# Attention periods without groups: values in one piece at the end, sums a period later, and an opening spread over more engines

### Which function is being tuned?

```python
scores = (q @ k.T) / sqrt(64);  scores = where(pos_i // 64 >= pos_j // 64, scores, -1e9)
attn = exp(scores - max);  attn = attn / (attn.sum(-1) + 1e-9);  a = attn @ v
x = a.transpose(0, 2, 1, 3).reshape(2304, 512)
h = maximum(maximum(x @ w1, x @ w2), x @ w3);  y = h @ w_out         # 512 -> 768 -> 512
h2 = y @ w_in;  out = (h2 * cos(h2)) @ w_out2                        # 512 -> 2048 -> 512
```

### Which lines change?

In the bare periods the four parts of the values move to the end of TensorE's period. The transpose of the sums works on heads three periods back instead of two and stands behind the maxima of `s1` and `s0`. The load of the inverses of the first pair of the later form (heads 8 and 9) moves one period forward (`inv_soon`), and three of the weight loads one period back or later in it. In the opening q and k of the first two heads are loaded from two engines, the rounding of the second head moves from GpSimd to ScalarE, memsets move between engines or behind the first low parts, one memset is left out, and the fills of TensorE go from 12 to 9.

```diff
--- before.py
+++ after.py
@@ -87,19 +87,20 @@
 
 LAG = {"x1": 1, "x2": 1, "x3": 1, "x4": 1, "vA": 2, "vB": 2, "vC": 2, "vD": 2, "take": 2, "sum": 2, "inv": 3, "inv_out": 3,
        "inv_in": 4, "norm0": 5, "norm1": 4, "norm_high": 4, "norm_low": 4, "split": -1, "load": -1, "load_v": 0, "split_v": 1,
-       "sums": 2, "inverse": 3, "spread": 3, "norm": 3, "high_soon": 3, "low_soon": 3}
+       "sums": 3, "inverse": 3, "spread": 3, "norm": 3, "high_soon": 3, "low_soon": 3, "inv_soon": 3}
 
 
 TURNED = H
 SOON = TURNED - 1
+NEXT = TURNED + 1
 SQUARE = 32
 LAG = {"full": LAG, "bare": LAG}
 PE_PERIOD = {
-    "bare": ["s1", "s0", "x1", "vA", "x2", "s4", "x3", "x4", "vB", "m", "vC", "vD"],
+    "bare": ["s1", "s0", "x1", "x2", "s4", "x3", "x4", "m", "vA", "vB", "vC", "vD"],
     "full": ["vA", "s1", "vB", "s0", "x1", "x2", "vC", "vD", "G1", "x3", "s4", "G3", "x4", "m", "G2"],
 }
 DVE_PERIOD = {
-    "bare": ["s1", "s0", "s4", "inverse", "spread", "norm", "norm_low", "W1", "low_soon", "x1", "x2", "x3", "x4", "W2", "sums"],
+    "bare": ["s1", "s0", "sums", "s4", "inverse", "spread", "norm", "norm_low", "W1", "W2", "low_soon"],
     "full": ["s0", "inv", "norm1", "norm0", "x1", "s1", "norm_low", "G1", "x2", "s4", "x3", "G3", "W1", "G2",
              "x4", "W2"],
     "end": ["inv", "G1", "norm1", "norm0", "norm_low", "G3", "G2"],
@@ -115,7 +116,7 @@
 }
 SP_PERIOD = {
     "bare": ["load", "copy_k", "W1", "copy_q", "W2", "load_v"],
-    "full": ["inv_in", "load", "G1", "sum", "inv_out", "copy_q", "W1", "load_v", "W2", "copy_k", "G3", "m", "G2"],
+    "full": ["inv_in", "load", "G1", "sum", "inv_out", "inv_soon", "copy_q", "W1", "load_v", "W2", "copy_k", "G3", "m", "G2"],
 }
 
 G_SLOTS = [0] * 11 + [5, 5, 5, 6, 5, 5, 5, 5] + [6, 5, 6, 5, 6, 5, 6, 5] + [6, 5, 6, 5, 5, 5, 5, 5, 5]
@@ -143,8 +144,8 @@
 
 W_SPLIT = {9: (0, 1, 2), 10: (3,), 11: (4, 5, 6, 7, 8, 9), 12: (10, 11, 12, 13, 14, 15, 16),
            13: (17, 18, 19, 20, 21, 22, 23)}
-W_LOADS = {3: (0,), 4: (1,), 5: (2,), 6: (3,), 7: (4,), 8: (5,), 9: (6, 7), 10: (8, 9), 11: (10, 11, 12, 13),
-           12: (14, 15, 16, 17)}
+W_LOADS = {3: (0,), 4: (1,), 5: (2,), 6: (3,), 7: (4,), 8: (5,), 9: (6, 7), 10: (8, 9), 11: (10, 11, 12),
+           12: (13, 14), 13: (15, 16, 17)}
 assert len(PIECES) == N_IN + KF2
 
 W_IN_SPLIT = [6 + 2 * i for i in range(N_IN - N_P1)]
@@ -182,10 +183,10 @@
 
 
 
-WARM = 12
+WARM = 9
 FILL = 512
 
-ZEROED = 10
+ZEROED = 4
 
 
 def walk(step, names, weights=()):
@@ -211,7 +212,7 @@
 
 
 
-FIRST_ITEM = {"load": 2, "load_v": 1, "split": 1}
+FIRST_ITEM = {"load": 2, "load_v": 1, "split": 2}
 
 
 def program(nc, qT, kT, v, w1, w2, w3, w_out, w_in, w_out2, ident_in, y_d, out):
@@ -363,6 +364,7 @@
         maxed = {s: sem("maxed_" + s) for s in SCORES}
         m_turned, m_high = sem("m_turned"), sem("m_high")
         marked, rows_set, rows_zero, rows_copied = sem("marked"), sem("rows_set"), sem("rows_zero"), sem("rows_copied")
+        odd_ones, even_ones, v_set = sem("odd_ones"), sem("even_ones"), sem("v_set")
         turned = {s: sem("turned_" + s) for s in STEPS}
         exped = {s: sem("exped_" + s) for s in STEPS}
         pt_low = {s: sem("pt_low_" + s) for s in STEPS}
@@ -530,15 +532,15 @@
                     sum_in(n)
                 elif name == "inv_out" and n % 2 and n >= TURNED:
                     inv_out(n)
-                elif name == "inv_in" and n % 2 and n >= TURNED:
+                elif (name == "inv_in" and n % 2 and n > NEXT) or (name == "inv_soon" and n == NEXT):
                     inv_in(n)
                 elif name == "weights":
                     load_wide(n)
                 elif name == "G" and GROUPS[n][1] == "out":
                     store_y(n)
 
-            load(0)
-            load(1)
+            for n in range(2):
+                sp.dma_start(qk_raw[0:D, n, 0:S], qT[0, n]).then_inc(qk_loaded[n], 16)
             load_v(0)
 
             sp.wait_ge(rows_zero, ZEROED)
@@ -686,7 +688,7 @@
                     if n < N_WHOLE:
                         pe.wait_ge(v_loaded[n // 2 % 2], 48 * (n // 4 + 1))
                         if n == 0:
-                            pe.wait_ge(rows_zero, ZEROED)
+                            pe.wait_ge(v_set, 3)
                     else:
                         pe.wait_ge(v_low, n + 1 - N_WHOLE)
                     if n > 0:
@@ -957,9 +959,6 @@
                 elif name == "weights":
                     split_weights(n)
 
-            V.memset(idle[:, 0:FILL].bitcast(F32), 0.0).then_inc(warm_set, 1)
-
-
             V.memset(k_hm[D:P, 0, :].bitcast(F32), 1.0).then_inc(marked, 1)
             V.memset(q_hm[D:P, 0, :].bitcast(F32), 0.0).then_inc(marked, 1)
             dve.wait_ge(marked, 2)
@@ -974,6 +973,7 @@
                 V.tensor_scalar(rows[D:MARK_END, 0, at:at + MARKS * BLOCK].rearrange("p (b i) -> p b i", b=MARKS),
                                 ident[D:MARK_END, D:MARK_END].unsqueeze(2).broadcast_to([MARKS, MARKS, BLOCK]),
                                 value, None, ALU.mult).then_inc(rows_set, 1)
+            V.memset(v_pairs[0][:, :, :, D:], 1.0).then_inc(even_ones, 1)
             walk(step, DVE_PERIOD, W_SPLIT)
             for g in range(G_FIRST[N_PERIODS], N_GROUPS):
                 group(g)
@@ -1184,6 +1184,8 @@
                 A(whole_t[:, f % 2, :], turns[:], ACT.Identity, bias=neg_magic).then_inc(whole_done, 1)
 
             act.dma_start(ident[:], ident_in).then_inc(ident_in_sem, 16)
+            for n in range(2):
+                act.dma_start(qk_raw[0:D, n, S:2 * S], kT[0, n]).then_inc(qk_loaded[n], 16)
             act.wait_ge(consts_set, 1)
 
             A(scratch, half_pi, ACT.Exp)
@@ -1191,6 +1193,7 @@
 
             act.wait_ge(ident_in_sem, 16)
             A(ident_r[:], ident[:], ACT.Copy).then_inc(ident_set, 1)
+            qk_split(1)
             walk(step, ACT_PERIOD, W_SPLIT)
             for g in range(G_FIRST[N_PERIODS], N_GROUPS):
                 if g == HIDDEN_EARLY:
@@ -1286,6 +1289,18 @@
                     ALU.subtract).then_inc(k_low, 1)
 
                 pool.wait_ge(q_low, n + 1)
+                if n == 0:
+                    set_values()
+
+            def set_values():
+
+                pool.wait_ge(k_low, 1)
+                M(v_pairs[1][:, :, :, D:], 1.0).then_inc(odd_ones, 1)
+                pool.wait_ge(odd_ones, 1)
+                pool.wait_ge(even_ones, 1)
+                for part in v_pairs + [v_raw]:
+                    M(part[KEYS[4]:P, :, 4, :], 0.0).then_inc(v_set, 1)
+                pool.wait_ge(v_set, 3)
 
             def q_low_part(n):
                 pool.wait_ge(qk_high, n + 1)
@@ -1336,16 +1351,12 @@
                     qk_split(n)
 
 
+            M(idle[:, 0:FILL].bitcast(F32), 0.0).then_inc(warm_set, 1)
             M(q_hm[0:D, :, 0:PAD].bitcast(F32), 0.0).then_inc(rows_zero, 1)
             M(k_hm[0:D, :, S:].bitcast(F32), 0.0).then_inc(rows_zero, 1)
-            M(k_lh[:, :, S:].bitcast(F32), 0.0).then_inc(rows_zero, 1)
-            for part in v_pairs:
-                M(part[:, :, :, D:], 1.0).then_inc(rows_zero, 1)
-            pool.wait_ge(rows_zero, 5)
+            pool.wait_ge(warm_set, 1)
             M(qk_hm[D:P, 1:3, :].bitcast(F32), 0.0).then_inc(rows_zero, 1)
-            for part in v_pairs + [v_raw]:
-                M(part[KEYS[4]:P, :, 4, :], 0.0).then_inc(rows_zero, 1)
-            pool.wait_ge(rows_zero, 9)
+            pool.wait_ge(rows_zero, ZEROED - 1)
             M(k_hm[MAX_ROW:P, 1:3, :].bitcast(F32), 1.0).then_inc(rows_zero, 1)
             pool.wait_ge(rows_zero, ZEROED)
             walk(step, POOL_PERIOD)
```

### Where does the old version spend its time?

How to read it: one execution, slowest core, us unless ns; L and a number is a source line. 1 busy time by engine, 2 the same in 40 slices (tenths; PEclk the granted TensorE clock), 3 DMA queues, 4 the chain that set the end, 5 groups by cost and what they waited for, 6 DMA issues and landing times.

```text
span 904.2 us, 15455 instructions
## 1 busy us (share of the span) xinstructions
PE 890.0 (98%) x5646; PEld 835.0 (92%) x5646; DVE 507.2 (56%) x1017; ACT 500.6 (55%) x997; POOL 202.4 (22%) x199
## 2 busy tenths in 40 slices
PE   8989899999999999999999999999999999999998
PEld 6878899999999999999999989999899998999997
DVE  4776874544545536332213688576576576576565
ACT  3566654554545445422232788566576567566665
POOL 9662452434333434211543000000000000000000
PEclk9999899999999999999999999999999999999999
DMA  5775323233233232103310600200200200200001
GB/s 134 191 199 137 100 61 80 73 85 75 54 87 74 67 93 55 54 22 98 122 62 15 235 1 1 70 1 1 70 0 0 70 0 0 70 0 0 36 1 36
DMA packets 52005, 57.09 MB, mean 63 GB/s; under 512 B 25201, under 2 KB 35930, under 8 KB 51946
## 3 DMA queue, kind: packets, MB, share of 16 engines
q1 hardware_dynamic: 51658, 56.10, 22.4%
q10 hardware_dynamic: 288, 0.20, 0.1%
HBM read 37.16 MB, written 9.49 MB: 52 GB/s over the span
## 4 chain that ended last, share of the span: by engine, by line
PE 94%; DVE 3%; ACT 1%; DMA 1%; SPq 1%; issue 1%; DVEq 0%; ACTq 0%
PE M_ps L730 8%; PE M_ps L731 8%; PE M_ps L732 8%; PE S_ps L829 5%; PE S_ps L828 5%; PE S_ps L827 5%; PE O_ps L801 4%; PE O_ps L799 4%; PE O_ps L800 4%; PE M_ps L801 4%; PE M_ps L799 4%; PE M_ps L800 4%; PE S_ps L629 3%; PE T_ps L678 2%; PE T_ps L828 2%; PE T_ps L829 2%
## 5 line engine op out<-in xcount | busy, mean ns | idle before, releaser
L730 PE MATMUL M_ps<-x,w_h 128*128 128x288 f32 x576 | 171.7, 298 | 0.0
L731 PE MATMUL M_ps<-x,w_l 128*128 128x288 f32 x576 | 170.2, 295 | 0.0
L732 PE MATMUL M_ps<-x,w_h 128*128 128x288 f32 x576 | 170.1, 295 | 0.0
L730 PEld LDWEIGHTS M_ps<-x,w_h 128*128 128x128 f32 x576 | 108.8, 189 | 1.6
L731 PEld LDWEIGHTS M_ps<-x,w_l 128*128 128x128 f32 x576 | 108.8, 189 | 0.1
L732 PEld LDWEIGHTS M_ps<-x,w_h 128*128 128x128 f32 x576 | 108.6, 189 | 0.0
L1211 ACT ACTIVATE away<-rest 128x384 f32<-128x384 f32 x96 | 50.5, 526 | 98.9 <-DVE rest L1006 98.9
L863 DVE TENSOR_REDUCE neg_max<-S_ps 128x1 fp32r<-128x192 f32 (+4 forms) x160 | 71.1, 482 | 58.2 <-PE S_ps L629 57.9
L1317 POOL TENSOR_TENSOR h_l<-h_f,h_h 128x288 fp32r<-128x288 f32 x48 | 39.3, 819 | 226.0 <-ACT h_h L1144 226.0
L1116 ACT ACTIVATE pt_h<-T_ps 128x448 fp32r<-128x448 f32 (+1 forms) x88 | 44.2, 502 | 78.8 <-PE T_ps L679 77.9
L928 DVE TENSOR_TENSOR m_tmp<-M_ps,m_tmp 128x288 f32<-128x288 f32 x48 | 21.9, 457 | 116.0 <-PE M_ps L732 115.8
(11 more groups left out here) (138 smaller groups left out, 2278.6 us busy)
## 6 DMA issues: line engine op xcount, KB each, us to landing
qk_hl<-qk_hm SPq DMA_DIRECT2D x64, 144.0 KB, 2.5
qk_raw<-qT SPq DMA_DIRECT2D x32, 144.0 KB, 2.9
qk_raw<-kT SPq DMA_DIRECT2D x32, 144.0 KB, 3.4
w_raw<-w SPq DMA_DIRECT2D x12, 384.0 KB, 4.6
y_d<-y_out SPq DMA_DIRECT2D x32, 144.0 KB, 1.8
y_raw<-y_d SPq DMA_DIRECT2D x6, 768.0 KB, 4.9
out<-o_out SPq DMA_DIRECT2D x17, 256.0 KB, 2.1
win_raw<-w_in SPq DMA_DIRECT2D x16, 256.0 KB, 6.9
```

The lines of the kernel that those rows point to most:

```text
L730: mm(o, w_h, x_h, start=k == 0, stop=False)
L731: mm(o, w_l, x_h, start=False, stop=False)
L732: last = mm(o, w_h, x_l, start=False, stop=k == KM - 1)
```

### What were the times without the change?

| | |
|---|---|
| median of 3 runs | 901.82 us (900.46 to 903.65) |
| profiled execution: time, span | 906.03 us, 904.2 us |
| TensorE busy | 890.0 us (98%) |
| VectorE, ScalarE, GpSimd busy | 507.2, 500.6, 202.4 us |
| mean granted TensorE clock | 0.994 |
| chain that ended last | PE 94%, DVE 3%, ACT 1%, DMA 1%, SPq 1%, issue 1% |

### What was expected?

TensorE was taken to carry the program, so the gains should last to the end: 3.2 + 2.2 + 1.2 + 2 = 8.6 us, giving 893 us, range 886.5 to 899.5 (faster 0.87, same 0.08, slower 0.05).

### Faster or slower?

Run time stayed within half a per cent, up by 0.5%.

| | before | changed |
|---|---|---|
| median | 901.78 us (900.17 to 905.53, 16 runs) | 906.83 us (904.81 to 908.99, 16 runs) |
| ratio | | 1.005, 95% interval 1.0039 to 1.0061 |
| profiled execution: time, span | 906.03, 904.2 us | 906.21, 904.4 us |

The change made the kernel 5 us (0.5%) slower; 893 us were forecast. The two profiled spans are almost equal mainly because the profiled execution before was 4.3 us longer than the median of its kernel; the stretches of low clock in the earlier trace rows belong to it.

What follows compares the result with a forecast made beforehand.

Steps and rivals of the forecast that it cites:

- The values at the end give the wait for the transpose most of a period of slack: Bare periods: values moved to the period's end no longer wait for VectorE's transpose, a TensorE stop of 0.40 us.
- the 0.4 us gained per period: Bare periods: removing the wait ahead of the values saves 0.4 us in about eight periods, 3.2 us.
- VectorE does the same work in total: Bare periods: moving the transpose behind the next period's first maxima leaves VectorE's total work the same.
- The 2.2 us of the wait behind the weight splits: One period where weight splits stand ahead of the transpose: its longest wait, 2.2 us, is gained, nothing certain for the clock.
- The 1.2 us of the opening: Opening: with nine fills and loads issued from two engines, the first scores start about 1.2 us sooner.
- The 2 us at the copies behind the weight loads: Later TensorE wait of 2.9 us for copies of q and k queued behind weight loads: 2 us gained.
- The way to the other side: SyncE queue delays the copies by 4 us more and matmuls wait for exponentials and maxima: 905 us; slower 0.05.
- The waits of 2.2 and 2.9 us: TensorE's waits for the transpose behind the weight splits and for the copies, taken as gains of 2.2 and 2 us.
- the granted clocks of 0.82 and 0.66: Clock 0.82 over 9 us after the splits' wait, 0.66 in the copies' stretch; nothing certain taken for the first.

### Why was the prediction wrong?

**Main cause.** The values in one piece at the end of the period take away the work that TensorE did while VectorE takes the maxima. The kernel before, in one bare period (start us, us, engine, instruction, [idle before]):

```profile
53.34 1.42 DVE L863 TENSOR_REDUCE neg_max<-S_ps 128x1 fp32r<-128x192 f32 x4
...
53.46 1.31 PE L704 MATMUL O_ps<-whole,v_odd 128*128 128x320 f32 x4
...
55.55 0.76 DVE L863 TENSOR_REDUCE neg_max<-S_ps 128x1 fp32r<-128x576 f32 x1 [0.78 <-PE S_ps L629]
...
56.11 0.82 PE L704 MATMUL O_ps<-whole,v_odd 128*128 128x256 f32 x4
...
56.69 0.54 PE L643 MATMUL S_ps<-ident_r,neg_max 128*1 128x128 f32 x5
```

In the old list the first part of the values stood between the turned scores `x1` and `x2` and the second ahead of the turned maxima `m`: 1.31 and 0.82 us of work that needs nothing of this period's maxima and runs while VectorE takes them. In the new list only turned scores stand there. TensorE arrives early at the last scores `s4`, which need the first maxima, and at `m`, which needs the last one, and waits: 6.2 us in all for maxima in the first 130 us, against 0.7 us in the kernel before. During the values at the end VectorE has no maximum to take, since the next scores come behind them. A bare period went from 6.07 us (30.35 us for five) to 6.70 us (33.52 us), which is 2.96 us of VectorE and 3.60 us of TensorE one after the other. With the new orders alone the kernel before took 905.98 us, 3.8 us more than the 902.14 us beside it. With maxima over 64 columns the changed kernel fell from 906.83 to 897.49 us and its period to 5.65 us, TensorE's own work, while the same cut left the kernel before at 901.78 us. By the medians the orders thus account for 3.8 of the 5 us; no run assigns the other 1.2 us.

**"The values at the end give the wait for the transpose most of a period of slack": right, and not enough.** That wait is gone from the list of TensorE's waits (3.0 us in all before, none after). The step that failed is the 0.4 us gained per period: the forecast took away one wait and kept all others as they were, though it moved 2.1 us of filling work away from two other waits. The gain of 0.4 us became a loss of 0.63 us a period, 5.4 us from the first scores of period 2 to those of period 10. The size of the wait was read rightly: 6.07 less 5.65 us of own work is 0.42 us. With short maxima, where the new waits vanish, five periods of the new order take 28.84 us and five of the old 30.21, 0.27 us less a period.

**"VectorE does the same work in total": right (507.2 and 510.1 us busy), and no argument.** What counts is where the work stands. VectorE takes its instructions in the order of its list, and the transpose, once behind the values, now stands ahead of the last maximum: it runs from 52.37 to 53.16 us and the maximum starts at 53.18. The Trainium skill, "TensorE: Matmul & The Clock Gate", section "Architectural detail: the array is 16× 32×32, not 1× 128×128", calls VectorE's queue strictly first in, first out; the trace agrees, with 0.03 us between the two. The scores for that maximum end at 52.98 us, so the transpose holds it up by at most 0.2 us, by an estimate from these rows. Put back behind the values, the transpose stands ahead of all maxima instead, and the kernel took 913.48 us; behind the last maximum it was not tried.

**The 2.2 us of the wait behind the weight splits: the wait went, the gain was about 1 us.** From the first scores of the last bare period to the turned maxima of the first full one the profiled execution before took 20.75 us (64.20 to 84.95) and the changed one 18.20 us (70.32 to 88.52). With both orders put back, the wait of 2.2 us in it and the clock at 1.00, the same stretch took 19.19 us (64.50 to 83.69): in these executions 1.0 us is the orders', the other 1.56 us the low clock of the old profile. The splits now hold up the first maxima instead. TensorE waited 0.8 us for these in the changed kernel, 1.7 us with the new orders alone, and 3.4 us with short maxima, where three splits, 4.99 us in all, stand directly ahead of them. The gain is had only once, the longer period about eight times.

**The 1.2 us of the opening: 0.93 us in the profiled pair, not shown to be the change's, and then lost.** The first scores start at 5.72 us instead of 6.65. But with the new orders alone, so with the old opening and its twelve fills, they started at 5.74 us: eleven of the fills took 3.91 us in that execution and 4.89 us in the profiled one before. The third head starts 0.73 us later than before (17.02 against 16.29). The four fills that stand for the first values now come in one piece ahead of the second head's scores and took 2.01 us; in the same place, with the new orders alone, they took 1.14 us, and the third head started at 16.14 us. There the trace records the full clock from 4.58 us on, in the changed kernel only from 13.46 us on (7.31 us in the profile before). So the late full clock of this execution cost the start, not the place of the fills; why it came late is not shown. With nine fills and the old orders the granted clock was 0.50 from 10 to 12 us; with twelve it stayed at 1.00. With the old orders, twelve fills and the rest of the change the kernel took 902.53 us against 902.12: opening and loads bring nothing measurable. The first rounding started at 4.21 us instead of 4.53 in this pair, but over all profiled executions at 4.21 to 5.32 us with loads from two engines and at 4.36 to 4.53 with loads from one. The Trainium skill, "DMA: Bandwidth & Descriptors", section "Issuing engines are not separate DMA queues", says that transfers from different issuing engines share the same DMA engines and that only issue time is saved; the traces agree: the opening's loads of k took 3.6 to 4.3 us to land in the five executions with two issuing engines, 3.1 to 3.2 us in the three with one.

**The 2 us at the copies behind the weight loads: no gain shown.** The wait fell from 2.95 to 2.22 us in the profiled pair. But with the old loads it was 1.1 us in another execution (short maxima in the kernel before) and did not appear in a third (the new orders alone), while with the new loads it was 1.7 to 2.4 us in all five. From the turned maxima of the first full period to those of the third, at a clock of 1.00, the old loads took 14.52 and 14.53 us and the new ones 14.67, 15.21 and 15.38 us. The load of the inverses, one period earlier, waits for its own store (1.71 us in the chain of the changed kernel) ahead of the copy, and the copy then takes 4.13 us to land. By the diff four weight loads, not three or two, go a period later.

**The way to the other side was named, and priced too low.** It put 905 us on copies delayed by SyncE and on matmuls that wait for exponentials and maxima. The maxima half was the outcome; the copies were not, and no wait for exponentials is among the longest. Five in a hundred was far too little for it: the old timeline showed 1.42 us of maxima behind the first scores and 1.31 us of values beside them, and what was left beside the maxima without these values had not been added up.

**Two terms rest on one execution.** The waits of 2.2 and 2.9 us, and the granted clocks of 0.82 and 0.66 beside them, were read from a profiled execution that was 4.3 us longer than the kernel's median.

### What carries over to other kernels?

Before moving work on the bounding engine, ask for each wait behind it what that work was hiding: for each step that waits on another engine, add up the work left between the step's producer and the step itself, and compare it with the time the other engine needs. A list in which one engine's long piece stands after all the handshakes makes two engines work in turn. Where a stop of 0.4 us is to be removed, moving only the late producer or its consumer by one place leaves the other waits their filling work; that was not tried here. And a wait that a term of the sum rests on should be read from more than one execution: the one at the copies was 2.95 us in one, 1.1 us in another, with the same loads.

### What did the runs show of the hardware?

- TensorE's clock in the opening differs between executions, and short stops alone don't explain it. With the old orders put back and nine fills TensorE had idled 0.59 us ahead of the first scores and 0.57 us ahead of `s4`, and from 10 to 12 us the granted clock was 0.50. With twelve fills there was no stop ahead of the first scores, only one of 0.59 us ahead of `s4` and some of 0.3 us or less, and the clock stayed at 1.00 up to 16 us. But with the new orders alone there were stops of 0.82, 0.38 and 0.77 us, and the clock stayed at 1.00 too.
- The windows show a granted clock of 1.00 also where the trace has no record of it yet. In the changed kernel the first record, of the full clock, stands at 13.46 us; ahead of it five turned maxima took 0.69 us and four fills 2.01 us, against 0.46 and 1.14 us with the new orders alone, where the first record stands at 4.58 us.
- The loss of clock differs from execution to execution: the profile before shows 0.66 from 105 to 115 us, around a wait of 2.95 us that ends at 106.98 us; the changed kernel shows 1.00 there, with a wait of 2.22 us.
